# Attention of a fused kernel: turned q and k of the strided heads copied out by one instruction of seven residues instead of six and the seventh

### What is the reference?

```python
stride = 32
scores = scale * np.matmul(q, k.transpose(0, 1, 3, 2))
pos = np.arange(S)
rel = pos[:, None] - pos[None, :]
mask_local = (rel >= 0) & (rel < stride)
mask_strided = (rel >= 0) & (pos[None, :] % stride == pos[:, None] % stride)
masks = np.stack([mask_local if h < H // 2 else mask_strided for h in range(H)], axis=0)
scores = np.where(masks[None, :, :, :], scores, -1000000000.0)
...
attn = attn / (np.sum(attn, axis=-1, keepdims=True) + 1e-09)
return np.matmul(attn, v).astype(np.float32)
...
attn_out = _attn_ref(**attn_kwargs)
x = np.ascontiguousarray(attn_out.transpose(0, 2, 1, 3)).reshape(B * S, H * D)
x = _moe_ref(x=x, **moe_kwargs)
return _moe2_ref(x=x, **moe2_kwargs)
```

### Which lines change?

The copy of a strided third is written as one access pattern of four dimensions (6 blocks, 7 residues of a tile, 5 tiles) instead of one of six residues and one of the seventh of tiles 0 and 1. Source rows of a block are 32 columns apart but 35 are read, so each block also reads the first three columns of the next one and writes them into the unused seventh places of tiles 2 to 4. For the last block these are three columns behind the third, which VectorE now clears once, in the two PSUM banks concerned, before anything else; TensorE waits for that once.

```diff
+    OVER = RMAX * ST - STRIDE
...
+        over_zeroed = sem("over_zeroed")
...
             full = cols.rearrange("p (t s a) -> p a s t", t=ST, s=RMAX)[:, m * PART // STRIDE:(m + 1) * PART // STRIDE]
-            turned = ps[:, 0:PART].rearrange("p (a r) -> p a r", r=STRIDE)
-            return [(full[:, :, 0:RMIN, :], turned[:, :, 0:RMIN * ST].rearrange("p a (s t) -> p a s t", t=ST)),
-                    (full[:, :, RMIN, 0:STRIDE - RMIN * ST], turned[:, :, RMIN * ST:STRIDE])]
+            one = ps[:, 0:1]
+            return [(full, bass.AP(tensor=one.tensor, offset=one.offset,
+                                   ap=[one.ap[0], [STRIDE, PART // STRIDE], [ST, RMAX], [1, ST]]))]
...
             pe.wait_ge(consts, 2)
+            pe.wait_ge(over_zeroed, 1)
...
         def attention_dve(dve):
 
+            for ps in qk_ps[0]:
+                ins = dve.memset(ps[:, PART:PART + OVER], 0.0)
+            ins.then_inc(over_zeroed, 1)
             dve.memset(v_loc[0:STRIDE, :], 0.0)
```

### Where does the old version spend its time?

The page is one execution under the profiler, slowest core; times in us unless marked ns, Lnnn a source line. Parts: engine busy times, 40 slices in busy tenths (PEclk is TensorE's granted clock), DMA queues, the critical chain, the costliest instruction groups (busy, mean ns, idle before and its releaser), DMA issues.

```text
span 593.1 us, 10093 instructions
## 1 busy us (share of the span) xinstructions
PE 573.8 (97%) x3171; PEld 455.4 (77%) x3172; DVE 315.4 (53%) x743; ACT 227.2 (38%) x709; POOL 153.7 (26%) x170
## 2 busy tenths in 40 slices
PE   5999999999999999999999999999999999999995
PEld 4777777777888788888888878888888888545884
DVE  5999999876666665666566641473613003012110
ACT  3788888743333333443434333203203203210011
POOL 5666666641100021223422210100300300311002
PEclk9999999999999999999999999999999999999999
DMA  9667777400000062000000000000392200460001
GB/s 180 156 163 173 174 175 186 98 21 19 18 18 19 18 238 99 19 18 19 34 18 18 18 19 19 32 1 1 141 402 94 86 0 1 161 236 26 0 1 67
DMA packets 68876, 47.21 MB, mean 80 GB/s; under 512 B 54744, under 2 KB 56760, under 8 KB 68848
## 3 DMA queue, kind: packets, MB, share of 16 engines
q1 hardware_dynamic: 64560, 40.49, 23.6%
q0 software_dynamic: 1920, 5.77, 2.7%
q10 hardware_dynamic: 2368, 0.59, 0.6%
HBM read 37.40 MB, written 9.96 MB: 80 GB/s over the span
## 4 chain that ended last, share of the span: by engine, by line
PE 91%; DVE 5%; DMA 2%; issue 1%; POOL 0%; ACT 0%; ACTq 0%; POOLq 0%; DVEq 0%
PE bank L601 17%; PE pair L601 16%; PE pair L1108 14%; PE bank L1121 7%; PE pair L1121 6%; PE pair L734 5%; PE pair L762 3%; PE pair L1178 3%; PE pair L718 3%; PE bank L1778 2%; PE pair L1756 2%; PE pair L732 2%; PE bank L745 2%; PE pair L1003 2%; PE bank L1017 2%; PE bank L1198 1%
## 5 line engine op out<-in xcount | busy, mean ns | idle before, releaser
L1651 POOL TENSOR_TENSOR rstd<-ln_small 128x1 f32 (+1 forms) x18 | 25.4, 1410 | 169.2 <-DVE ln_small L669 169.2
L1074 POOL DMA_INDIRECT out<-work,lead_sidx x18 | 18.9, 1049 | 189.8 <-ACT work L1067 155.2
L601 PE MATMUL pair<-w_hi,x_hi 128*128 128x512 f32 x144 | 58.6, 407 | 0.1
L601 PE MATMUL pair<-w_hi,x_lo 128*128 128x512 f32 x144 | 56.4, 392 | 0.0
L601 PE MATMUL bank<-w_hi,lnT_hi 128*128 128x512 f32 x144 | 56.3, 391 | 0.0
L601 PE MATMUL pair<-w_lo,x_hi 128*128 128x512 f32 x144 | 56.1, 390 | 0.0
L601 PE MATMUL bank<-w_lo,lnT_hi 128*128 128x512 f32 x144 | 56.0, 389 | 0.0
L601 PE MATMUL bank<-w_hi,lnT_lo 128*128 128x512 f32 x144 | 56.0, 389 | 0.0
L1056 DVE SCALAR_TENSOR_TENSOR lead_h<-pair,lead_h 128x512 fp32r<-128x512 f32 x18 | 12.5, 692 | 73.3 <-ACT lead_h L1052 73.3
L1108 PE MATMUL pair<-big_x,lead_hi 128*128 128x512 f32 x128 | 50.2, 392 | 0.1
L1108 PE MATMUL pair<-big_x,lead_lo 128*128 128x512 f32 x128 | 49.8, 389 | 0.0
(11 more groups left out here) (275 smaller groups left out, 1273.4 us busy)
## 6 DMA issues: line engine op xcount, KB each, us to landing
entry<-in_moe_w SPq DMA_DIRECT2D x12, 1024.0 KB, 8.5
arena<-in_q SPq DMA_DIRECT2D x32, 144.0 KB, 2.9
x_dram<-work SPq DMA_DIRECT2D x18, 256.0 KB, 2.0
arena<-in_moe_w SPq DMA_DIRECT2D x8, 512.0 KB, 7.4
arena<-in_k SPq DMA_DIRECT2D x28, 144.0 KB, 3.1
arena<-in_v SPq DMA_DIRECT2D x16, 144.0 KB, 2.3
work<-in_v SPq DMA_DIRECT2D x16, 135.0 KB
arena<-in_moe_w_in SPq DMA_DIRECT2D x8, 256.0 KB, 3.3
```

Source lines behind the costliest of these rows:

```text
L601: ins = pe.matmul(ps[:, cols], a, b, start=first and n == 1, stop=last and n == 3 * len(lhs))
L1074: pool.indirect_dma_start(out=out, out_offset=bass.IndirectOffsetOnAxis(ap=lead_sidx[:, tile:tile + 1], axis=0), in_=lead_y[tile % 2], in_ ...
L1651: pool.tensor_tensor(rstd[:, bass.ds(t, 1)], var_eps, minus_half, ALU.pow).then_inc(rstd_ready, 1)
```

### How long did it take before?

| What | Value |
|---|---|
| Median time, three runs (lowest to highest) | 594.94 us (594.88 to 595.42) |
| Profiled execution: its own time | 594.89 us |
| Profiled execution: its span | 593.1 us |
| Granted TensorE clock, mean | 0.998 |
| Busy over the span: PE, PEld, DVE, ACT, POOL | 97%, 77%, 53%, 38%, 26% |
| Busy in 40 to 60 us (of 20.00 us): PE, DVE, ACT, POOL | 19.79, 19.19, 17.00, 12.04 us |
| Busy in 60 to 80 us (of 20.00 us): PE, DVE, ACT, POOL | 19.69, 19.02, 17.37, 13.72 us |
| Chain that ended last, share of the span: PE, DVE, DMA | 91%, 5%, 2% |

### Did it help?

Run time stayed within half a per cent, up by 0.13%.

The kernel takes 595.49 us (median of 18 runs, 595.04 to 596.33), against 594.75 us before in runs beside it (18 runs, 594.08 to 595.42): a ratio of 1.0013, 95% interval 1.0007 to 1.0019. It is slower by about 0.7 us, a small loss that is clear of the noise. The 18 times fall in two groups, eleven from 595.04 to 595.53 us and seven from 595.88 to 596.33; what parts them is not shown.

The account below looks back on a forecast made before the run. The prediction took TensorE to bound the attention loop. Of a ceiling of 1.6 us and 0.4 us of TensorE's waits for VectorE it counted about a fifth: 594.94 - 0.4 = 594.5 us, range 593.3 to 595.3.

Parts of the forecast that it names:

- TensorE bounds the kernel in the loop: Attention loop, about 115 of 593 us: TensorE, busy 19.79 and 19.69 of 20 us, sets the pace; VectorE follows close behind.
- What the strided copies save becomes idle time, as VectorE has caught up by 60.77 us: Attention loop: VectorE's savings on strided copies mostly turn idle before 60.77 us, where it has caught up with the scores.
- VectorE saves from nothing to 0.2 us a third: Strided k copies: two new instructions fill 0.85 to 1.06 us against 1.01, saving 0 to 4 us over 24 thirds.
- ScalarE saves nothing: Attention loop: ScalarE loses three small instructions an iteration but gains no time.
- the clears hide: Ahead of the loop: two new clears, some 0.2 us of VectorE, hide behind the first loads.
- The strongest way to the other side: 24 strided thirds: k reaches TensorE some 0.05 us later each, ending near 596.2 us; slower by over 0.2% had chance 0.07.

### Why was the prediction wrong?

**What happened.** The kernel went from 594.75 to 595.49 us because copying each strided third of the turned k (192 tokens, two heads) now takes VectorE 1.08 us instead of 1.01, three times an iteration, and VectorE set the pace of the attention loop. With VectorE's copies alone changed, six iterations took 86.74 us, as with the whole change, against 85.93 before; with ScalarE's copies alone changed, 85.97.

**"TensorE bounds the kernel in the loop": the step that failed.** The prediction read this from TensorE's busy share (19.79 of 20 us) and from how little it is seen to wait for VectorE (2 us in all). But VectorE ran back to back (19.19 of 20 us), and its one long record was itself a wait. A row-sum addition of 4 columns had 0.61 us where its like takes 0.15, and ended at 61.98, just behind GpSimd's subtraction of 1.27 us at 61.95. The loop is: VectorE's queue, with the three strided copies in it, reaches the reciprocal; GpSimd normalises and subtracts; VectorE's next addition is held until that ends; then come the copies that TensorE needs. Cutting GpSimd's subtraction in two took the addition to 0.15 us, six iterations from 85.93 to 83.48 us, and the kernel to 591.64 us. With the subtraction off VectorE's way the change cost almost nothing: 83.57 us for the six iterations with it against 83.48 without. A loop bound by TensorE could not have gained from the cut, as no wait of TensorE for GpSimd is seen in it.

The Trainium skill ("SBUF — State Buffer", Who interferes with whom) states that GpSimd and VectorE share one pair of ports, that a VectorE instruction in one of its two-port modes, which a tensor-scalar instruction can enter, contends for it, and that the one that comes second is blocked for the whole of the other's instruction. The addition is a tensor-scalar instruction; that it ends 0.03 us behind the subtraction, and is short once the subtraction is, agrees. No view shows the mode in which it ran, and no run varied the kind of VectorE's instruction.

**"What the strided copies save becomes idle time, as VectorE has caught up by 60.77 us": failed.** VectorE did catch up there: its 0.11 us of idle time before the maximum at 60.77 us was gone after the change. But this idle time is behind the reciprocal that releases GpSimd. What VectorE loses earlier moves that reciprocal, hence GpSimd's subtraction, hence the end of the hold. Between 51.3 and 63.5 us the changed kernel, 0.23 us ahead at first, lost 0.15 us of its lead. Of three times 0.07 us about 0.06 is absorbed: behind the first strided copy another addition was held too, and its record shrank from 0.21 to 0.15 us. Left are about 0.15 us in this iteration; over six the loss was 0.81 us, 0.14 us each.

**"VectorE saves from nothing to 0.2 us a third": mis-sized, and of the wrong sign.** The copy of 210 elements was put at 530 ns and took 528. But 1.06 us for two, set against 1.01 us, is already a loss of 0.05 us and not "nothing", and the gain was hoped for from 0.85 us, which lets the new instructions overlap as the old ones did and which no row gave. Among the old ones the overlap was of the small copy with the end of the large one. With the small copies left out, the third took 0.97 us, so a small one cost 0.02 us; two large ones in a row do not overlap (1.08 us for two of 528 ns). The change pays 0.05 us for 30 more elements to save 0.02.

**"ScalarE saves nothing" and "the clears hide": right.** With only these in place the kernel took 594.78 us against 594.90 beside it. The two clears took 0.09 us together, not some 0.2.

**The strongest way to the other side**, k handed over 0.05 us later in each of 24 thirds and 596.2 us at the end, named the right copies and nearly the right size, but gave it too small a chance. In the loop the loss was 0.81 us over 18 thirds, 0.045 us each; the kernel lost 0.7 us and not 1.2, and the profiled execution had reached the second iteration 0.37 us earlier than before, for a reason that no run shows. Its path was another than the measured one: TensorE's own wait for the copy of k stayed a single one of 0.4 us, and the delay went over GpSimd and the held addition. The predicted 594.5 us, with a range to 595.3, missed 595.49 us because it left this delay out.

### What carries over to other kernels?

Price a small instruction by how much later the next one starts because of it, not by its record: here, a record of 172 ns was 20 ns of engine, and merging the instruction away at the cost of 30 more elements lost time. Where two engines are both busy for 95% or more of a loop, do not give the bound to the busier one unseen: look for records far longer than their like (0.61 us for an addition that takes 0.15), since a held instruction counts as busy. And see which engine's instruction ends where they end; shortening that one may be worth more (here 3 us) than the change at hand.

### What did the runs show of the hardware?

Not expected: GpSimd's elementwise subtraction from memory to memory held a VectorE instruction of 4 columns for up to 0.6 us, once an iteration, and cutting it in two gave 0.5% of the whole kernel. The two halves took 0.73 us each against 1.27 for the whole, so the cut costs GpSimd 0.2 us and pays all the same. Not every VectorE instruction was held. The maximum that starts at 60.77 us in the kernel before runs beside the same subtraction and takes 0.68 us, as long as this one of nearly the same size, which falls in GpSimd's idle time:

```profile
56.20 0.68 DVE L868 TENSOR_REDUCE neg_max<-pair 96x4 f32<-96x512 f32 x1
...
57.24 1.04 POOL L566 TENSOR_TENSOR work<-work,row_stats 96x512 f32<-96x512 f32 x1 [2.01 <-DVE row_stats L881]
```

The maxima read the scores in PSUM; the addition reads and writes the row sums in SBUF. Which of these differences counts, no run shows.

A copy of 180 elements into places 126 elements apart took 476 ns, one of 192 in a row 353 ns, and 30 more scattered elements took 52 ns, 1.7 ns each. The Trainium skill ("SBUF — State Buffer", Door 1: The DMA port swizzle) says that an access which goes on to another 16-byte line pays a penalty. The scattered copies agree in direction; no run separated the reads from the writes.

The chain of waits is a weak witness where two engines are this close. On the page of the profile it gave PE 91% and VectorE 5% before, 82% and 11% after, and again 91% and 4% with VectorE's copies alone changed, whose iterations are as long as after:

```profile
PE 82%; DVE 11%; issue 3%; DMA 2%; ACT 1%; POOL 0%; DVEq 0%; ACTq 0%; POOLq 0%
```

```profile
PE 91%; DVE 4%; DMA 2%; issue 1%; POOL 0%; ACT 0%; ACTq 0%; DVEq 0%; POOLq 0%
```
